# Sixteen attention pairs written out, with constant waits, in place of a loop over register values

## The diff under test

The loop over pairs goes, and each of the sixteen pairs is emitted with its number as a constant. Every wait then compares with a constant. The `hold` steps of attention go (six on TensorE: one in `scores`, three in `turn`, two in `pair`), so a wait stands directly ahead of its instruction. The bias wait of VectorE stands only in the first batch of each pair of heads. TensorE's wait for the values moves from the head of `mix` into `turn`, between the first transposes and the wait for the second head's probabilities.

```diff
     def run_pairs(eng, pair):
-        pair(0, 0, first=True)
-        with eng.Fori(0, (PAIRS - 2) // 2) as m:
-            for k in range(2):
-                pair(m * 2 + k + 1, (k + 1) % 2)
-        pair(PAIRS - 1, 1, last=True)
+        for n in range(PAIRS):
+            pair(n, n % 2, first=n == 0, last=n == PAIRS - 1)
...
                 act.wait_ge(mixed, n * 2 + grp + 1)
-                hold(act, a.passed)
-                act.activation(xT[:, ds(n * S + c0, c1 - c0)], psO[:, 0:c1 - c0], ACT.Copy).then_inc(o_ev, 1)
+                act.activation(xT[:, n * S + c0:n * S + c1], psO[:, 0:c1 - c0], ACT.Copy).then_inc(o_ev, 1)
...
-                if e == 0:
+                if e == 0 and n % B == 0:
                     dve.wait_ge(bias_in[qt], (n // B + 1) * 16 * BIAS_LOADS)
...
                 dve.wait_ge(scored, u + 3 - units(qt))
-                hold(dve, a.passed)
...
-                hold(pe, a.passed)
...
                 for kt in range(QT - 1):
                     upper_turn(kt, kt * P)
                     lower_turn(kt, kt * P)
+                if values:
+                    pe.wait_ge(v_in[par], (n // 2 + 1) * 16 * V_LOADS)
                 pe.wait_ge(normed, norms(n, qt, 1))
-                hold(pe, a.passed)
...
             def mix(n, par, grp, tiles):
                 c0, c1 = GROUPS[grp]
-                if tiles[0] == 0:
-                    pe.wait_ge(v_in[par], (n // 2 + 1) * 16 * V_LOADS)
-                    if not (isinstance(n, int) and n == 0 and grp == 0):
-                        pe.wait_ge(o_ev, n * 2 + grp)
+                if tiles[0] == 0 and n * 2 + grp:
+                    pe.wait_ge(o_ev, n * 2 + grp)
...
-                    turn(n, par, qt, first and qt == 0)
                     back, grp, tiles = MIX[qt]
+                    turn(n, par, qt, first and qt == 0, values=grp == 0 and tiles[0] == 0)
```

More of the change, by code:

```diff
@@ L679, in scores, with turn @@
                 last.then_inc(scored, 1)
-            def turn(n, par, qt, first=False):
+            def turn(n, par, qt, first=False, values=False):
                 step = n * QT + qt
```

## The program it belongs to

```python
scores = scale * np.matmul(q, k.transpose(0, 1, 3, 2))
...
scores = scores + bias.transpose(2, 0, 1)[None, :, :, :]
scores = scores - np.max(scores, axis=-1, keepdims=True)
attn = np.exp(scores)
attn = attn / (np.sum(attn, axis=-1, keepdims=True) + 1e-09)
return np.matmul(attn, v).astype(np.float32)
```

## Where the time went without the edit

| What | Value |
|---|---|
| Time, median of 3 runs | 995.93 us (992.6 to 996.75) |
| Profiled execution: time, span | 995.38 us, 993.6 us |
| Instructions | 21121 |
| TensorE matmuls busy | 947.0 us (95% of the span) |
| TensorE weight loads busy | 763.1 us (77%) |
| VectorE, ScalarE, GpSimd busy | 463.2, 454.6, 308.4 us |
| One pair in the loop | 16.16 us: GpSimd's operation of line 501, once in each pair, starts 13 times from 152.0 to 345.9 us |

### One profiled run, no edit

One profiled execution on the slowest core, in us unless ns is written; L12 is line 12 of the kernel. 1 busy time (PEld: TensorE's weight loads), 2 busy tenths in 40 slices (PEclk: granted clock), 3 DMA queues, 4 the chain that ended last, 5 costly groups with the idle time before them and its releaser, 6 DMA issues. The chain is left out here.

```text
span 993.6 us, 21121 instructions
## 1 busy us (share of the span) xinstructions
PE 947.0 (95%) x7083; PEld 763.1 (77%) x7084; DVE 463.2 (47%) x1076; ACT 454.6 (46%) x891; POOL 308.4 (31%) x362
## 2 busy tenths in 40 slices
PE   5999999999999998999999999998799999999996
PEld 2555766666666666999999999996578887888874
DVE  6888477777777775411111111125554215511133
ACT  7667367777777774412121212124155225522243
POOL 0000067677777765202020202023112222222221
PEclk8999999999999999999999999998899999999998
DMA  6752633634526222200000000140283315611100
GB/s 206 219 187 111 174 91 84 168 87 127 131 59 184 63 57 69 60 32 1 32 0 32 0 32 0 38 164 11 86 327 127 125 43 192 206 53 42 42 34 26
DMA packets 109800, 92.47 MB, mean 93 GB/s; under 512 B 66685, under 2 KB 84223, under 8 KB 109760
## 3 DMA queue, kind: packets, MB, share of 16 engines
q1 hardware_dynamic: 106240, 81.19, 26.9%
q0 software_dynamic: 3520, 10.75, 3.2%
HBM read 71.58 MB, written 21.12 MB: 93 GB/s over the span
## 5 line engine op out<-in xcount | busy, mean ns | idle before, releaser
L498 POOL TENSOR_TENSOR prob<-t,rinv 128x576 f32<-128x576 f32 x128 | 144.1, 1147 | 190.5 <-DVE rinv L619 185.6
L1204 PE MATMUL psS<-mid,big 128*128 128x384 f32 x1152 | 201.1, 334 | 2.2 <-ACT big L962 2.0
L1204 PEld LDWEIGHTS psS<-mid,big 128*128 128x128 f32 x1152 | 199.4, 188 | 2.7 <-DVE mid L1030 2.1
L952 POOL TENSOR_TENSOR hlo<-prod,hhi 128x384 fp32r<-128x384 f32 x48 | 49.2, 1025 | 236.2 <-ACT hhi L979 236.2
L527 ACT ACTIVATE t<-t,tmin 128x576 f32<-128x576 f32 x144 | 110.1, 767 | 8.1 <-DVE tmin L596 6.5
L596 DVE CUSTOM_DVE_ANT_1 t<-psS,bias_t 128x576 f32<-128x576 f32 x144 | 104.6, 762 | 18.4 <-PE psS L672 9.0
L1466 DVE TENSOR_TENSOR htl<-psTO,hth 128x512 fp32r<-128x512 f32 x42 | 29.0, 691 | 145.4 <-ACT hth L1399 145.4
L1043 DVE TENSOR_TENSOR prod<-left,psS 128x384 f32<-128x384 f32 x48 | 26.6, 554 | 148.9 <-PE psS L1204 148.0
L672 PE MATMUL psS<-k,q 64*128 64x288 f32 x512 | 82.8, 440 | 1.0 <-ACT k L520 0.7
L734 PE MATMUL psTO<-pt,vraw 128*64 128x320 f32 (+1 forms) x512 | 79.3, 421 | 1.5 <-ACT xT L543 0.7
L979 ACT ACTIVATE hhi<-prod 128x384 fp32r<-128x384 f32 x48 | 25.2, 525 | 108.3 <-DVE prod L1043 108.3
(11 more groups left out here) (218 smaller groups left out, 1786.3 us busy)
## 6 DMA issues: line engine op xcount, KB each, us to landing
xT<-in_moe_w SPq DMA_DIRECT2D x56, 512.0 KB, 5.9
bias_scratch<-bias_t SPq DMA_DIRECT2D x12, 886.5 KB, 4.6
qraw<-in_q SPq DMA_DIRECT2D x64, 128.0 KB, 2.4
bias_t<-bias_scratch SPq DMA_DIRECT2D x16, 288.0 KB, 3.3
x_scratch<-x SPq DMA_DIRECT2D x18, 256.0 KB, 2.0
kraw<-in_k SPq DMA_DIRECT2D x32, 128.0 KB, 2.2
vraw<-in_v SPq DMA_DIRECT2D x32, 128.0 KB, 2.3
bias_t<-bias_scratch SPq DMA_DIRECT2D x16, 256.0 KB, 4.2
```

The costliest lines, as they stand in the source:

```text
L498: pool.tensor_tensor(prob[:, w, e * S:(e + 1) * S], t[:, w, e, :], rinv[:, w, e:e + 1].broadcast_to([P, S]), ALU.mult).then_inc(normed, 1)
L952: pool.tensor_tensor(hlo[:, f, :], prod[:, f % 2, :], hhi[:, f, :].bitcast(F32), ALU.subtract).then_inc(h_lo, 1)
L1204: end = pe.matmul(o, w[:, i, k, f * P:(f + 1) * P], x[:, k, :], start=(z == 0), stop=(z == len(ops) - 1))
```

## Timing with the edit

The edit saved 0.65% of the run time.

The kernel after the change takes 988.36 us (median of 7 runs, 986.74 to 989.94), the kernel before 994.77 us in the same measurement: a ratio of 0.9935, 95% interval [0.9921, 0.995]. That is 6.4 us, where 6 were forecast. The profiled execution's span went from 993.6 to 986.5 us.

A forecast was written before the change was run, and what follows sets the result against it. The prediction took TensorE to bound the kernel in attention's looped pairs. A fifth of 35 us of issue time, 6 to 7 us, was to be saved: 995.93 - 6 = about 990 us, range 979 to 999 us.

The forecast's parts named there:

- Faster, by about 6 us, to 990 us: Whole kernel: 995.93 - 6 = about 990 us; chance 0.52 of being faster by over 0.5%.
- TensorE sets the pace, and the other engines' waits should move nothing: Looped pairs: TensorE is busy 49.58 and 49.62 of 50 us, the others 35.6 to 38.4; their shorter waits save nothing.
- A fifth of TensorE's 30.8 us of issue time in 200 us is real: Idle before weight loads in the looped pairs: 35 us over 226 us, of which 6 to 7 us can be saved.
- the gaps before the score matmuls are mostly hidden: Attention on TensorE: the largest issue row, 12.6 us in 200 us, lies mostly behind value matmuls.
- the free time of 0.4 us in 50 us: Looped pairs: TensorE's records leave 0.42 and 0.38 us free per 50 us, under 2 us over 14 pairs.
- Register waits, register arithmetic, extra steps and branches are one cost, removed together: TensorE in attention: sequencer work counted as issue time, 30.8 us in 200 us; the change removes arithmetic, steps and seven branches.
- The wait for values was moved out of the gap: Between last transpose and value matmuls: the wait goes where it is long fulfilled; no size of its own.
- The way to the other side: written-out code has to be fetched, and TensorE stalls: Fourteen written-out pairs: fetch stalls of half a microsecond each end at about 1002 us; slower by over 0.5%, chance 0.15.
- What attention saves reaches the end, since TensorE stays full in the stage behind it: Stage behind attention: the whole saving, taken as 6 us, reaches the kernel's end.

## Looking back

### Why the prediction was right, and where two of its steps were not

The main cause of the measured gain: TensorE's handovers in attention became shorter, from 0.30 us (0.42 where the loop's register waits stood too) to 0.24 us between the last ordinary transpose and the first value matmul, in four of the five tiles of a pair. A pair of heads takes 15.44 us in place of 16.15, and the fifteen spacings of the sixteen pairs 231.1 in place of 241.7 us. The largest part belongs to the extra semaphore steps on TensorE that stood between a wait and its matmul: with these alone put back into the changed kernel it takes 997.8 us, against 988.4, and the spacings sum to 241.5 us. Some of that is stops of TensorE that came back with the steps and that the changed kernel does not show; with the bias loads cut, so that no long stop is left, the steps still cost 7.0 us. Writing out the loop by itself gains nothing; with only that done the kernel takes 997.8 us, beside 995.1 us for the kernel before. The reverse, a loop without those steps, was not tried.

- *Faster, by about 6 us, to 990 us.* It came to 988.4 us and 6.4 us. But that the number is so close is luck: it is the difference of two terms that were both missed. In the traces attention gave 10.5 us and not 6, and 5.5 us were lost later.
- *TensorE sets the pace, and the other engines' waits should move nothing.* Right: with the steps of VectorE and ScalarE put back into the changed kernel it takes 987.8 us, against 988.4.
- *A fifth of TensorE's 30.8 us of issue time in 200 us is real.* Issue time is idle time before TensorE's weight loads with no engine named. This term was mis-sized: 6 to 7 us over attention were forecast, and 10.5 us came. The issue time fell by 14.1 us in 200 us, to 16.7, partly into waits for VectorE, and the pace gained 0.71 us a pair, some 9 us in 200. The reason given for a small share, that the gaps before the score matmuls are mostly hidden, fits the trace: 10.5 of their 12.6 us stayed. The estimate was held down by the free time of 0.4 us in 50 us between TensorE's records; but the handovers shrank with next to no idle record. The count of matmuls in the same 50 us (598 to 608, then 628 to 632) does show the gain.
- *Register waits, register arithmetic, extra steps and branches are one cost, removed together.* They are not one. Constants and no loop take an ordinary pair from 16.15 to 15.95 us; what went is the wide handover at the register waits, 0.16 us in each looped pair. The steps on TensorE are worth 0.31 us a pair by the shortest pairs with them (about 15.75 against 15.44), 0.06 us at each of five handovers, and 0.4 us by the median pair. Another 0.1 to 0.2 us lies between the kernel that only has its loop written out (15.95) and the changed one with TensorE's steps put back (15.75 to 15.85). They differ in the place of the wait for values, the bias wait and the steps of VectorE and ScalarE; the first and the last were undone one by one in the changed kernel and cost 0.05 us a pair at most there, and the bias wait was not tried by itself. That remainder was not taken apart.
- *The wait for values was moved out of the gap.* This moves nothing in the changed kernel: with the wait put back it takes 988.95 us, against 988.4, with the same 15.44 us a pair.
- *The way to the other side: written-out code has to be fetched, and TensorE stalls.* Half a microsecond in fourteen pairs is 7 us, which ends at 1003 us with nothing saved and at 997 us with the saving; the forecast's 1002 us counts next to no saving. Stops were real, but in another form than was forecast: not in each pair, but of 1.1 to 1.7 us in a few, and in none of the changed kernel. With the loop alone written out, one pair took 18.2 us. With 18 semaphore steps a pair put into the changed kernel where they cost next to nothing by themselves, four pairs were long, and TensorE stood 1.45 us in the middle of a run of transposes that has no wait. All five stops of over 1 us that the experiments show lie within the bursts in which the bias of the next heads is loaded; with those loads cut to 8 columns in the kernel with TensorE's steps put back, pairs of 17.45 and 17.90 us fell to 16.06 and 16.53, and no such stop was left. A packet of the instruction queue passes 2.3 to 3.1 us before each stop ends, where such packets come some 6 to 15 us apart. That the stop is the wait for code is inferred from this, from its beginning inside a run of matmuls of one line, and from the traffic; no view names it. The Trainium skill (Runtime: NRT & Kernel Launch, Instruction fetch mechanics) says that an engine streams its code in blocks of 16 KiB, with the cost of crossing into a block mostly hidden, and that kernels prefer full unrolling where possible. The packets of the instruction queue here, 42 with 0.69 MB, about 16 KB each, agree with that size. "Mostly hidden" agrees as well, if the stops are waits for code: some two dozen packets pass in each written-out attention, and one or two stops are seen in three of the kernels. What the measurement adds is the price of those few, and that full unrolling by itself gained nothing here. The changed kernel's packets fall inside those bursts too (at 182.4, 243.2 and 302.8 us), and none of its pairs exceeds 15.51 us. Why it escapes is open; the three written-out programs of 19631 to 19679 instructions show no such stop, the three of 19871 to 20011 do. That it escapes is part of its gain: with 18 steps a pair in harmless places attention took 5.6 us more.
- *What attention saves reaches the end, since TensorE stays full in the stage behind it.* This step failed. From the start of the bilinear stage to the first scatter of the experts 5.5 us went again, behind a place where TensorE is not full. The two traces show the order of events. At the start of the experts GpSimd copies the list of tokens and issues the first gather. Its timeline in the kernel before, with the idle time in brackets:

```profile
707.28 0.23 POOL L1353 COPY gid<-toks 128x1 int32<-128x1 int32 x1 [16.19 <-issue]
708.47 1.17 POOL L1356 DMA_INDIRECT xg<-x_scratch,gid  x1 [0.96 <-POOL gid L1353]
```

and after:

```profile
695.57 0.19 POOL L1344 COPY gid<-toks 128x1 int32<-128x1 int32 x1 [16.56 <-issue]
698.24 1.17 POOL L1347 DMA_INDIRECT xg<-x_scratch,gid  x1 [2.48 <-issue]
```

The gather starts 2.67 us after the copy in place of 1.19, waiting for "issue". The DMA view of the kernel after shows in that gap, from 696 to 697 us, one packet and nothing else (queue: packets, MB, share):

```profile
q14 instruction: 1, 0.01, 2.7%
```

Before, there is no instruction packet from 704 to 709 us. That GpSimd's longer program comes here to a piece of code that is still to be loaded is inferred from this; no view says for which engine a packet is. TensorE then waits for the gather, where before it did not, and its clock stays low longer. The windows of the kernel before, from 0.2 us before VectorE writes the list of tokens (us, then busy PE, PEld, DVE, ACT and POOL with their counts, granted clock, DMA share, GB/s):

```profile
705.00:709.00 4.00, 0.16 (x2) 0.07 (x1) 2.43 (x8) 0.00 (x0) 0.76 (x2) 0.77 0.11 41
709.00:713.00 4.00, 2.38 (x20) 2.38 (x21) 1.67 (x4) 0.00 (x0) 0.64 (x1) 0.50 0.23 66
713.00:717.00 4.00, 2.38 (x11) 1.66 (x10) 2.73 (x4) 0.60 (x1) 1.14 (x2) 0.88 0.17 23
717.00:721.00 4.00, 3.47 (x15) 2.44 (x14) 1.09 (x4) 1.21 (x2) 0.30 (x2) 1.00 0.99 362
```

and the same stretch after, 12 us earlier:

```profile
693.00:697.00 4.00, 0.13 (x2) 0.03 (x1) 2.46 (x8) 0.00 (x0) 0.19 (x1) 0.77 0.11 40
697.00:701.00 4.00, 2.17 (x18) 1.97 (x18) 1.48 (x4) 0.00 (x0) 1.17 (x1) 0.50 0.16 49
701.00:705.00 4.00, 2.03 (x7) 1.47 (x8) 1.25 (x2) 0.60 (x1) 1.07 (x2) 0.50 0.04 16
705.00:709.00 4.00, 4.00 (x11) 3.13 (x10) 1.99 (x4) 0.00 (x0) 0.38 (x3) 0.52 0.84 230
```

The granted clock falls to 0.50 (1.2 GHz) in both while TensorE stands idle for 5 us. Before, it is back at 1.00 (2.4 GHz) within 12 us of the list of tokens; after, it is at 0.52 in the window that begins 12 us behind it. The expert's first eight matmuls take 3.78 us in place of 2.12 (TensorE's timeline, before and then after):

```profile
715.56 2.12 PE L1522 MATMUL psS<-big,xth 128*128 128x512 f32 x8 [1.62 <-issue]
```

```profile
701.94 1.09 PE L1500 MATMUL psTO<-ident,xg 128*128 128x128 f32 x4 [1.45 <-DMA xg<-x_scratch,gid]
...
704.34 3.78 PE L1513 MATMUL psS<-big,xth 128*128 128x512 f32 x8 [1.03 <-ACT xth L1379]
```

They begin 11.2 us behind the list of tokens, where it was 10.4. The weights come later as well: SyncE begins to issue them 11.9 us behind the list in place of 10.1, and ScalarE waits for a piece of them (before, then after):

```profile
720.85 1.06 ACT L1384 ACTIVATE ewh<-xT 128x1024 fp32r<-128x1024 f32 x1 [0.34 <-DMA xT<-in_moe_w]
```

```profile
712.67 1.06 ACT L1375 ACTIVATE ewh<-xT 128x1024 fp32r<-128x1024 f32 x1 [2.52 <-DMA xT<-in_moe_w]
```

The late gather is not peculiar to one execution. In all seven kernels that were traced with the pairs written out, the gather waits 2.45 to 2.73 us for "issue" behind that copy, and the stretch to the first scatter takes 341.7 to 345.2 us, against 339.7 in the one trace of before. The size of the loss varies more than the gather does: where the gather waited 2.46 us, the stretch took 341.7, 342.5 and 343.6 us. The times bear out a loss, too: attention's 10.5 us became 6.4 in the medians. The mean granted clock of the timed runs, 0.976 to 0.982 in the changed kernel and 0.979 to 0.987 in the kernel before, points the same way, though the two overlap. How the loss divides between the late gather, the clock and the late weights was not tried; nor was a program in which that code is already there.

### What to carry to other kernels

On TensorE, which sets the pace here, 18 semaphore steps in a pair cost next to nothing in the midst of runs of matmuls, and about 0.06 us at each handover of a tile, where the step stood between a wait and its instruction: count such handovers, and look at the distance of the records' starts there, or at the matmuls done in a stretch, not at idle or busy time. Unrolling buys constant waits and pays in code (42 instruction packets in place of 24 here): look for idle time with no engine named inside runs without waits, and for instruction packets beside it, also in stages behind the one that was unrolled. A saving in one stage is booked only when the landmarks of the stages behind it have moved by as much.

### What was not expected of the hardware

In the changed kernel with 18 more semaphore steps a pair in the midst of its runs, TensorE stood still for 1.45 us in the middle of a run of transposes with nothing to wait for, twice, at 180 and 305 us, both times while bias was being loaded. After the second stop its granted clock was 0.50 (1.2 GHz) for about 3 us, so that stop was paid for twice. The pair behind it took 17.72 us, where others took 15.4. After the other stops of over 1 us in these traces the clock stayed at 1.00.

A delay of 1.5 us on GpSimd, which is otherwise mostly idle there, probably a piece of code that came late, was followed by a longer time at the lower clock on TensorE, and by a stretch 2 to 5.5 us longer.
